# Turning a head's row maxima into a row with two products in place of four

## What was changed

The columns of maxima of a head now lie in two groups of 98 columns in place of four. Within a group, one tile's maxima stand at column 96 and another's at column 64; tile 4's stand at column 32 of the first. Two products turn the groups into rows on partitions 96, 64 and 32 of the PSUM bank. ScalarE copies partition 96 (tiles 0 and 2, 256 elements into two stretches of 128), partition 64 (tiles 1 and 3, likewise) and partition 32 (tile 4, 64 elements).

```diff
-        negmax = [sb(att, f"negmax{i}", [P, FULL, MROW + 2], F32R) for i in range(2)]
+        negmax = [sb(att, f"negmax{i}", [P, 2, MROW + 2], F32R) for i in range(2)]
+        MAX_AT = [(0, MROW), (0, BLK), (1, MROW), (1, BLK), (0, BLK // 2)]
...
                 act.wait_ge(row_out, h + 1)
-                a.activation(q_aux[MROW:MROW + 1, r, 0:512], bank[MROW:MROW + 1, ROW_BANK, :], ACT.Copy)
-                a.activation(q_aux[MROW:MROW + 1, r, 512:S], bank[BLK:BLK + 1, ROW_BANK, 0:BLK], ACT.Copy
+                row = q_aux[MROW:MROW + 1, r, 0:FULL * P].rearrange("p (n i q) -> p n i q", n=2, i=2)
+                for i, at in enumerate((MROW, BLK)):
+                    a.activation(row[:, :, i, :], bank[at:at + 1, ROW_BANK, 0:2 * P].rearrange("p (n q) -> p n q", n=2),
+                                 ACT.Copy)
+                a.activation(q_aux[MROW:MROW + 1, r, FULL * P:S], bank[BLK // 2:BLK // 2 + 1, ROW_BANK, 0:BLK], ACT.Copy
                              ).then_inc(row_placed, 1)
...
-                at = (t, MROW) if t < FULL else (0, BLK)
-                d.reduce_max(negmax[h % 2][:, at[0], at[1]:at[1] + 1], max_view(t), AX.X, negate=True).then_inc(max_done, 1)
+                n, at = MAX_AT[t]
+                d.reduce_max(negmax[h % 2][:, n, at:at + 1], max_view(t), AX.X, negate=True).then_inc(max_done, 1)
...
-                for t in range(FULL):
-                    last = t_.matmul(bank[0:MROW + 2, ROW_BANK, t * P:(t + 1) * P], negmax[h % 2][:, t, :],
+                for n in range(2):
+                    last = t_.matmul(bank[0:MROW + 2, ROW_BANK, n * P:(n + 1) * P], negmax[h % 2][:, n, :],
                                      ident_r[:], start=True, stop=True)
                 last.then_inc(row_out, 1)
```

## The program it belongs to

```
scores = (q @ k.T) / sqrt(64)                # 576 x 576 for each of 32 heads
scores = where(block_i >= block_j, scores, -1e9)     # blocks of 64
scores = scores - max(scores, axis=-1)
attn   = exp(scores); attn = attn / (sum(attn) + 1e-9)
out    = attn @ v
```

## Where the time went without the edit

| | |
|---|---|
| median of three runs | 1148.91 us |
| the profiled execution | 1147.8 us, span 1146.0 us |
| TensorE (PE) busy | 1117.8 us, 98% of the span |
| VectorE (DVE) busy | 498.3 us, 43% |
| ScalarE (ACT) busy | 409.0 us, 36% |
| mean granted TensorE clock | 0.994 |
| chain that ended last | PE 92%, POOL 2%, DVE 2% |
| PE, products of the row (L1621) | 128, 249 ns each in the median |
| ACT, copies of the row (L876, L877) | 32 of 589 ns and 32 of 214 ns |
| DVE, reductions (L1120) | 160, 276 to 759 ns |

### Its profile

How to read it: one execution, slowest core, us unless ns; L and a number is a source line. 1 busy time by engine, 2 the same in 40 slices (tenths; PEclk the granted TensorE clock), 3 DMA queues, 4 the chain that set the end, 5 groups by cost and what they waited for, 6 DMA issues and landing times.

```text
span 1146.0 us, 18247 instructions
## 1 busy us (share of the span) xinstructions
PE 1117.8 (98%) x6632; PEld 1027.8 (90%) x6633; DVE 498.3 (43%) x1038; ACT 409.0 (36%) x762; POOL 252.4 (22%) x326
## 2 busy tenths in 40 slices
PE   5999999979999999999999999999999999999998
PEld 4999999979889898989998999899999999999997
DVE  6556566747344343433333333554333333333322
ACT  5555555423223233323333333433223222222322
POOL 8566576631020101010000002601000100100000
PEclk9999999989999999999999999999999999999999
DMA  8898877433535353535343744611101110100000
GB/s 188 216 227 189 187 169 163 113 124 122 184 120 170 115 165 121 165 119 165 119 162 120 145 137 148 207 55 37 47 19 47 37 46 18 37 27 0 28 1 28
DMA packets 88671, 128.62 MB, mean 112 GB/s; under 512 B 33500, under 2 KB 42972, under 8 KB 88608
## 3 DMA queue, kind: packets, MB, share of 16 engines
q1 hardware_dynamic: 76240, 96.32, 30.1%
q0 software_dynamic: 7280, 21.77, 6.4%
q10 hardware_dynamic: 5088, 9.70, 2.9%
HBM read 87.52 MB, written 31.06 MB: 103 GB/s over the span
## 4 chain that ended last, share of the span: by engine, by line
PE 92%; POOL 2%; DVE 2%; issue 2%; DMA 1%; ACT 1%; DVEq 0%; SPq 0%; ACTq 0%; POOLq 0%
PE bank L1542 25%; PE bank L1544 24%; PE bank L1543 24%; PE bank L1660 7%; PE bank L1576 2%; PE bank L1642 2%; PE bank L1641 2%; PE bank L1706 2%; PE bank L1589 1%; POOL token_at L751 1%; PE bank L1621 1%; PE bank L1825 1%; POOL k_hl L718 1%; POOL q_lh L711 1%; DMA xg<-x_rows,idx_all 0%
## 5 line engine op out<-in xcount | busy, mean ns | idle before, releaser
L1513 DVE SCALAR_TENSOR_TENSOR gg<-tt,bank 128x384 f32<-128x384 f32 x96 | 53.2, 554 | 198.4 <-ACT tt L1053 198.4
L1660 PE MATMUL bank<-v_aug,ex 128*128 128x128 f32 x960 | 129.3, 277 | 0.0
L1053 ACT ACTIVATE tt<-bank 128x384 f32<-128x384 f32 x96 | 47.1, 491 | 229.0 <-PE bank L1544 227.5
L1660 PEld LDWEIGHTS bank<-v_aug,ex 128*128 128x128 f32 x960 | 121.8, 192 | 2.4
L1120 DVE TENSOR_REDUCE negmax<-bank 128x1 fp32r<-128x576 f32 (+4 forms) x160 | 83.4, 540 | 82.5 <-PE bank L1576 79.6
L767 POOL DMA_INDIRECT xg<-x_rows,idx x37 | 35.2, 952 | 321.0 <-DVE xtl L1383 312.5
L886 ACT ACTIVATE ex<-bank 128x448 f32<-128x448 f32 (+2 forms) x128 | 61.0, 502 | 83.5 <-PE bank L1642 83.5
L1389 DVE SCALAR_TENSOR_TENSOR ht1l<-bank,ht1h 128x384 fp32r<-128x384 f32 (+1 forms) x64 | 31.4, 491 | 121.2 <-ACT ht1h L931 121.1
L1542 PE MATMUL bank<-xth,wa 128*128 128x384 f32 (+1 forms) x256 | 80.8, 316 | 3.1 <-DVE xtl L1383 2.0
L1544 PE MATMUL bank<-xth,wa 128*128 128x384 f32 (+1 forms) x256 | 80.3, 314 | 0.0
L1389 DVE SCALAR_TENSOR_TENSOR ht0l<-bank,ht0h 128x384 fp32r<-128x384 f32 (+1 forms) x64 | 31.4, 491 | 112.3 <-ACT ht0h L931 110.6
(11 more groups left out here) (230 smaller groups left out, 2916.1 us busy)
## 6 DMA issues: line engine op xcount, KB each, us to landing
stage<-in_moe_w SPq DMA_DIRECT2D x64, 512.0 KB, 3.8
y_slots<-gb SPq DMA_DIRECT2D x42, 256.0 KB, 3.8
k_raw<-in_k_t SPq DMA_DIRECT2D x30, 288.0 KB, 5.2
y_slots<-ybuf ACTq DMA_DIRECT2D x15, 512.0 KB, 3.8
v_tr<-in_v_t SPq DMA_DIRECT2D x16, 288.0 KB, 5.1
out<-obuf SPq DMA_DIRECT2D x6, 768.0 KB, 3.5
q_raw<-in_q_t SPq DMA_DIRECT2D x15, 288.0 KB, 4.1
k_aux<-k_hl SPq DMA_DIRECT2D x30, 144.0 KB, 3.1
```

Source lines behind the costliest of these rows:

```text
L1053: a.activation(tt[:], bank[:, 3 + f % 4, 0:T2], ACT.Relu, bias=0.5, scale=1.0 / 6.0).then_inc(relu_ready, 1)
L1513: d.scalar_tensor_tensor(out=gg[f % 2][:], in0=tt[:], scalar=1.0, in1=bank[:, 3 + f % 4, 0:T2], op0=ALU.min, op1=ALU.mult).then_inc(g_read ...
L1660: last = t_.matmul(bank[:, O_BANK + i, t * ON:t * ON + WN], ex[h % 2][:, at:at + P], v_all[pair % 2][:, v_at:v_at + WN], start=c == 0, sto ...
```

## Measured

Run time stayed within half a per cent, up by 0.18%.

The changed kernel takes 1150.47 us in the median (1148.17 to 1153.42), beside 1148.55 us (1146.63 to 1149.72) for the kernel before in the same comparison: a ratio of 1.0018, 95% interval 1.001 to 1.0026, so about 2 us slower. The profiled execution took 1151.3 us, with a span of 1149.5 us.

The account below looks back on a forecast made before the run. The prediction took TensorE to set attention's pace, with a wait for VectorE's reduction in each head; 0.20 us saved went into that wait, so a steady head summed to 0: 1148.6 us, 1146.7 to 1150.0, within 0.2% at 0.87.

Parts of the forecast that it names:

- The steady head: TensorE between tiles 4 and 3: 0.20 us saved per head goes into the wait for VectorE's reduction, so the sum is 0.
- The 6 us that the products' own time would give: Row products in 32 heads: if the 0.08 us is no wait, all 6.2 us come off, 1142.7 us; faster 0.08.
- The copies: ScalarE's copies of the row: 0.97 in place of 0.80 us, 0.17 longer; products end 0.20 earlier, so the row stands.
- The strongest way to a slower time: Strided copies at 0.8 us each put the row 0.25 us past its slack in 32 heads, 1157 us; slower 0.05.
- that TensorE sets the pace in all of attention: Attention stage: TensorE sets the pace, waiting for VectorE at one place in each head; a steady head's sum is 0.
- a few tenths: Outside steady heads: only the last row, with no maxima behind it, and the smaller tile to clear can give this gain.

## Afterwards

### Why the prediction was wrong

The prediction was 1148.6 us, 1146.7 to 1150.0, with no change to be measured; the kernel took 1.0018 times as long (1.001 to 1.0026), 1150.47 us. Point by point:

**The steady head: right.** The prediction said that two products of 0.10 us saved per head go into TensorE's wait for VectorE's reduction of tile 4. The wait was put at 0.08 us before and at 0.28 us after. The two products freed 0.17 us, and the row after shows 0.17 us idle; the 0.08 us itself no row shows. From the load for tile 4 to that for tile 3 it is 1.39 us in both kernels. The 6 us that the products' own time would give did not come.

**The copies: right.** Three copies in place of two were forecast 0.17 us longer, with the row placed where it was. They take 173.47 - 172.48 = 0.99 us, before 0.81, and the row is placed 1.71 us after tile 4 in both kernels. With the three copies alone the kernel took 1147.66 us, a ratio of 1.0 (0.9991 to 1.0009).

**The strongest way to a slower time: wrong.** It was sought in copies of 0.8 us each. Two strided copies take 0.77 us together.

**The step that failed: that TensorE sets the pace in all of attention, and that a head in which nothing ends later leaves the time alone.** In the last ten heads, from 172 us on, TensorE keeps its spacing nearly to the end, but GpSimd's own list ends later and releases the experts' stage: TensorE stands idle for 3.03 us until the first gathered tokens come, and for 6.04 us with the change. GpSimd waits for the landing of two scatters per head, 15.4 us in seven waits before the change, and for a last one behind the loop. The prediction put no price on those waits, nor on what fewer products can do to them.

**The main cause.** The kernel is slower because scatters of token numbers land later: in the profiled executions the seven waits grew from 15.4 to 18.0 us, the last scatter landed after 3.33 us in place of 2.02, and the first gather behind it started 4.5 us later. With the scatters moved behind the attention loop, the kernel took 1152.65 us with the change and 1152.60 without it, five runs each, so that the change then costs nothing that these runs can tell (-1.2 to 1.7 us). The products are the part that does it: with two products and two copies the kernel took 1151.08 us, with four products and three copies 1147.66.

How they do it is shown for a part of the time. Fetches of instructions are transfers of 16 KB each that come about every 14 us in attention, and with 64 products fewer in TensorE's stream they come later (at 183.2, 214.6, 231.8 and 243.2 us, before at 180.2, 209.0, 223.4 and 237.6). Before the change none of them fell into a wait for a scatter. After it the one at 243.2 fell among the packets of the last scatter, with no other traffic: two of its 64 packets came only where the fetch ended, and it landed 1.3 us later, 1.3 of the 4.5 us. With the first two heads and the size of the tile left as before the change (1151.0 us), a fetch fell into the seventh wait, 2.71 us in place of 1.25, and another among the last scatter's packets, 3.27 us in place of 2.02, each time with two packets where the fetch ended; these make 2.7 of the 3.5 us by which the first gather of that kernel came later. The fetch at 214.6 us fell into the fifth wait, 2.21 us; in seven kernels with no fetch there this wait was 1.18 to 2.08 us, so its price stays open. With two products in the last twelve heads only, the fetches stayed within 2 us of where they were before the change, the seven waits were 15.5 us in all, and the kernel took 1148.22 us, a ratio of 1.0003 (0.9994 to 1.0012); one fetch, at 210.8 us, fell into its fifth wait, which was 3.27 us in place of 2.01. The profile names no engine for a fetch; that these are TensorE's is inferred from the runs: by some 40 products or more fewer they moved 1.4 to 8.4 us later, by one more copy per head on ScalarE 2.4 us earlier at most.

The Trainium skill, in "Runtime: NRT & Kernel Launch", section "Instruction fetch mechanics", says that an engine's instructions are refilled in blocks of 16 KiB by DMA, and that the cost of this is mostly hidden. The size agrees with the trace, 0.61 MB in 37 packets. TensorE's heads keep their spacing up to head 29 when the fetches move, which agrees too; but here a cost comes out elsewhere, as 1.3 us at another engine's scatter. In "DMA: Bandwidth & Descriptors", section "Queues, rings and completion order", it says that a DMA engine goes round its queues and drains a whole packet of one before it turns to the next. The trace fits that: two of the scatter's 64 packets came at 244.54 us, where the packet of 16 KB ended.

**A smaller part: a shift of the start.** The smaller tile of maxima, of which the prediction hoped a few tenths, is cleared sooner. TensorE starts its first row 0.65 us earlier and is 1.0 us ahead at the second head, but a load of K, issued at the same time as before, lands later: ScalarE, which copies the second head's row only after its first copy of what this load brings, starts that one at 23.68 to 23.76 us in four kernels with the smaller tile, and at 22.36 to 23.50 in five with the old one, one of them with two products in these heads (22.92). With the longer copies, all heads from the third on start some 0.5 us late; with two products, three copies and the old tile it is 0.04 to 0.17 us. A start later by 0.2 us alone, with four products, cost nothing (1147.93 us, 1.0001, 0.9992 to 1.001).

**What stays open.** The largest growth, 2.0 of the 4.5 us, lies in the second to fourth waits (4.55, 1.25 and 4.11 us after, 2.36, 2.50 and 3.04 before), beside loads and stores of the heads. A fetch came at 183.2 us, 0.2 us ahead of the second wait, but the packets of that wait's scatters run on to 186.6 us, far behind its end. The kernel with three copies and four products had 4.16, 1.25 and 3.64 there, with no fetch in them. So such waits need no fetch; that the scatters come at another time against this traffic is a rival that no run isolates. With 52 idle products ahead of the change, which bring the fetches back to within 4.2 us of their old places, the kernel still took 1149.71 us, 1.7 us over the kernel before. One fetch lay in its first wait (3.63 us, before 2.42); another came at the end of its fourth (4.54 us), which was 4.34 us in a kernel with two products and no fetch there. A stream with all fetches clear of the scatters was not tried. Each trace is of one execution, and the waits of the executions that were only timed are not known.

### What to carry to other kernels

Find out for each stage which engine's waits end last: a TensorE busy for 98% of the span hid both a limit set by VectorE in every head and ten heads in which GpSimd's list ended later than TensorE's. Where an engine waits for a small transfer to land, any other transfer can count, and the fetch of instructions is one; here an edit that removed 64 products moved the fetches that followed by 2 to 8 us. A change that frees nothing on the path should be forecast with a range as wide as such landings vary, a few us here, not by the scatter of the kernel before.

### What the hardware showed that was not expected

With a fetch of 16 KB of instructions among its packets, a scatter of 64 small packets landed after 3.33 us in place of 2.02, with the DMA otherwise idle; two of the 64 packets had come behind the fetch. SyncE's issues of loads are longer at the same places: that of two loads of K took 2.39 us at 168.51 us, where a fetch starts at 168.4, and 1.29 us before the change, where none does. In two more kernels with a fetch at 168.2 us it took 2.33 and 2.41 us, in the five others without one 1.29. Before and after:

```profile
167.95 1.29 SPq L469 DMA_DIRECT2D k_raw<-in_k_t  x2
...
168.51 2.39 SPq L471 DMA_DIRECT2D k_raw<-in_k_t  x2
```

The execution of the changed kernel also varies more, by 5.3 us from the fastest to the slowest, before by 3.1 us.
